# Attention's fill: the gate columns from position 128 on are transposed as three parts and subtracted after the transposes, and VectorE's early order is changed

**Profile.** How to read it: one execution, slowest core, us unless ns; L and a number is a source line. 1 busy time by engine, 2 the same in 40 slices (tenths; PEclk the granted TensorE clock), 3 DMA queues, 4 the chain that set the end, 5 groups by cost and what they waited for, 6 DMA issues and landing times. The chain is left out here.

```text
span 792.5 us, 16723 instructions
## 1 busy us (share of the span) xinstructions
PE 706.8 (89%) x4883; PEld 624.0 (79%) x4883; DVE 548.3 (69%) x1666; ACT 308.9 (39%) x781; POOL 331.6 (42%) x476
## 2 busy tenths in 40 slices
PE   4999999997358898987989989998999999999996
PEld 2899999995137784857787878974988899899996
DVE  6898999986677687877888665473645366456552
ACT  3443343341035160422544545541534255345440
POOL 4788787783013140411532525451415044151451
PEclk9999999998559899999999999999999999999999
DMA  9877777733452520332333454254645244451610
GB/s 204 216 218 206 213 207 219 214 107 116 111 172 81 175 64 36 105 96 81 122 106 98 120 162 166 62 185 159 211 141 182 59 139 155 136 183 43 206 36 19
DMA packets 102232, 109.57 MB, mean 138 GB/s; under 512 B 39341, under 2 KB 87086, under 8 KB 102160
## 3 DMA queue, kind: packets, MB, share of 16 engines
q1 hardware_dynamic: 91840, 88.21, 38.4%
q0 software_dynamic: 4080, 12.61, 4.9%
q10 hardware_dynamic: 6240, 7.86, 3.1%
HBM read 89.45 MB, written 20.02 MB: 138 GB/s over the span
## 5 line engine op out<-in xcount | busy, mean ns | idle before, releaser
L639 POOL TENSOR_TENSOR parts_w2l<-all_w,parts_w2h 128x320 fp32r<-128x320 f32 x128 | 112.0, 900 | 278.0 <-ACT parts_w2h L626 277.7
L713 DVE SCALAR_TENSOR_TENSOR l_hl<-bank,l_hh 128x384 fp32r<-128x384 f32 (+1 forms) x138 | 78.0, 566 | 95.9 <-ACT l_hh L709 93.4
L709 ACT ACTIVATE l_hh<-bank 128x384 fp32r<-128x384 f32 (+1 forms) x138 | 68.9, 499 | 133.7 <-PE bank L680 123.7
L676 PE MATMUL bank<-l_xh,parts_w1h 128*128 128x384 f32 x256 | 90.6, 354 | 10.7 <-DVE l_hl L713 9.7
L677 PE MATMUL bank<-l_xl,parts_w1h 128*128 128x384 f32 x256 | 87.0, 340 | 0.0
L678 PE MATMUL bank<-l_xh,parts_w1l 128*128 128x384 f32 x256 | 86.9, 340 | 0.0
L633 DVE TENSOR_TENSOR parts_w1l<-all_w,parts_w1h 128x384 fp32r<-128x384 f32 x128 | 77.6, 638 | 1.0 <-ACT parts_w1h L619 0.6
L700 PE MATMUL bank<-parts_w2h,l_hh 128*128 128x320 f32 x232 | 74.4, 321 | 0.7 <-DVE l_hl L713 0.5
L1507 PE MATMUL bank<-parts_w2h,l_hh 128*128 128x320 f32 x192 | 68.9, 359 | 3.3 <-issue 1.7
L702 PE MATMUL bank<-parts_w2h,l_hl 128*128 128x320 f32 x232 | 71.6, 309 | 0.0
L701 PE MATMUL bank<-parts_w2l,l_hh 128*128 128x320 f32 x232 | 71.5, 308 | 0.0
(11 more groups left out here) (270 smaller groups left out, 1694.0 us busy)
## 6 DMA issues: line engine op xcount, KB each, us to landing
all_w<-in_moe_w SPq DMA_DIRECT2D x16, 1024.0 KB, 5.6
all_w<-in_moe_w SPq DMA_DIRECT2D x10, 1280.0 KB
all_w<-in_moe_w SPq DMA_DIRECT2D x32, 256.0 KB, 6.3
all_w<-in_moe_w ACTq DMA_DIRECT2D x6, 1280.0 KB
att_kT<-in_kT SPq DMA_DIRECT2D x24, 256.0 KB, 2.8
att_qD<-in_qT SPq DMA_DIRECT2D x48, 128.0 KB, 3.2
att_qT<-in_qT SPq DMA_DIRECT2D x24, 256.0 KB, 3.2
rows<-parts_pad SPq DMA_DIRECT2D x8, 483.0 KB, 7.0
```

Source lines behind the costliest of these rows:

```text
L639: ops.tensor_tensor(sh.w2l[:, r, p, :], sh.w2[:, p, :], sh.w2h[:, r, p, :].bitcast(FP), ALU.subtract).then_inc(sh.w2_low, 1)
L676: T.matmul(dst, sh.w1h[:, r, k, f], xh[:, k, :], start=k == 0, stop=False)
L709: return nc.scalar.activation(hh, src, ACT.Relu)
L713: return nc.vector.scalar_tensor_tensor(hl, src, 0.0, hh.bitcast(FP), ALU.max, ALU.subtract)
```

**Timings so far.**

| what | value |
|---|---|
| time, median of three runs | 794.95 us |
| the profiled execution's own time, and its span | 794.18 us, 792.5 us |
| busy over the span: PE, DVE, POOL, ACT | 89%, 69%, 42%, 39% |
| mean granted TensorE clock over the span | 0.955 |
| PE busy, 0 to 10 us / 10 to 14 us | 0.70 us / 3.60 us |
| PE busy, 14 to 21.3 us | 5.40 of 7.30 us |
| PE busy, 40 to 70 us / 130 to 160 us | 29.83 us / 29.90 us |
| PE busy and granted clock, 190 to 220 us (routing) | 10.94 us, 0.52 |
| VectorE's scan that makes G | from 11.26 us, 1.75 us long |
| ten transposes of later columns on PE (L496, L497) | starts 16.90 to 17.46 us, 0.22 us each |
| chain that ended last: PE, DMA, all else | 27%, 2%, under 3% |

**Task.**

```python
def _attn_ref(q, k, v, i_gate, f_gate, o_gate):        # B, H, S, D = 4, 8, 768, 40
    for t in range(S):
        m_new = np.maximum(f_gate[:, :, t] + m, i_gate[:, :, t])
        f_stab = np.exp(f_gate[:, :, t] + m - m_new)
        i_stab = np.exp(i_gate[:, :, t] - m_new)
        m = m_new
        C = f_stab[:, :, None, None] * C + i_stab[:, :, None, None] * np.einsum('bhd,bhe->bhde', vt, kt)
        n = f_stab[:, :, None] * n + i_stab[:, :, None] * kt
        h_tilde = np.einsum('bhde,bhe->bhd', C, qt)
        denom = np.maximum(np.abs(np.einsum('bhd,bhd->bh', n, qt)[:, :, None]), 1.0)
        y[:, :, t] = sigmoid(o_gate[:, :, t]) * h_tilde / denom

def reference(...):
    x = attention output as rows, 3072 x 320
    x = _moe_ref(x, ...)            # 8 experts with a capacity, each token to one of them
    return _moe2_ref(x, ...)        # 8 experts, each token to its best one
```

**Modification.** For positions 128 to 767 VectorE no longer forms ig - m - G on the 96 partitions (two operations of 96x640). TensorE transposes ig, m and G for each of the five later chunks, fifteen transposes in place of ten, into the bank p_L. ScalarE copies the turned ig to colT and takes exp of the turned G; VectorE then subtracts the turned m and the turned G from colT, two operations of 128x160. The transposes stand right behind those of the first chunk, ahead of all steps, and the four filling matmuls between them are gone. VectorE's order changes too: the first remainder of the later G (part_rest(1, 0)) comes before the first log weights, the later columns come between the log weights and the weighted scores of step -1, and the second remainder (part_rest(1, 1)) comes behind the first weighted scores, no longer ahead of them. ScalarE takes the first later part between the first chunk's parts 0 and 1, and its second later part and the later columns ahead of the first exponentials.

```diff
@@ -121,8 +121,10 @@
         upto = [slice(0, (3 - i) * BH) for i in range(3)]
         gate = sb("gate", [3 * BH, 2, S])
         ig, fg = gate[:, 0, :], gate[:, 1, :]
-        m, lf, G, col, rm = (sb(x, [3 * BH, S]) for x in ("m", "lf", "G", "col", "rm"))
+        m, lf, G, rm = (sb(x, [3 * BH, S]) for x in ("m", "lf", "G", "rm"))
+        col = sb("col", [3 * BH, P])
         rest = [sb(f"rest{i}", [3 * BH, S]) for i in range(2)]
+        later = slice(BH, NC * BH)
         spans = [slice(0, P), slice(P, S)]
         G_parts = sb("G_parts", [3 * BH, S], BF)
         pick_row = sb("pick_row", [3 * BH, BH], BF)
...
@@ -279,7 +281,7 @@
 
             def step(c, k, last):
                 if k == UPC - 3:
-                    pool.wait_ge(colT_done, 2)
+                    pool.wait_ge(later_cols, 1)
                 if not (last and k + 3 >= UPC):
                     col_mask(c, k + 3)
                 if not (last and k + 2 >= UPC):
@@ -315,12 +317,18 @@
                 nc.scalar.activation(xT[:, 0:2, :].rearrange("p j t -> p (j t)"), p_L[:, 0:2 * P], ACT.Copy).then_inc(xT_done, 1)
                 nc.scalar.activation(xT[0:KT[2][1], 2, :], p_L[0:KT[2][1], 2 * P:3 * P], ACT.Copy).then_inc(xT_done, 1)
 
-            def gate_columns(n):
-
-                width = (BH, (NC - 1) * BH)[n]
-                act.wait_ge(gates_T, n + 1)
-                nc.scalar.activation(colT[:, n * BH:n * BH + width], p_T[:, n * BH:n * BH + width], ACT.Copy).then_inc(colT_done, 1)
-                nc.scalar.activation(eG[:, n * BH:n * BH + width], p_T[:, (NC + n) * BH:(NC + n) * BH + width], ACT.Exp).then_inc(eG_done, 1)
+            def first_columns():
+
+                act.wait_ge(gates_T, 1)
+                nc.scalar.activation(colT[:, 0:BH], p_T[:, 0:BH], ACT.Copy).then_inc(colT_done, 1)
+                nc.scalar.activation(eG[:, 0:BH], p_T[:, BH:2 * BH], ACT.Exp).then_inc(eG_done, 1)
+
+            def later_columns():
+
+                n = (NC - 1) * BH
+                act.wait_ge(gates_T, 2)
+                nc.scalar.activation(colT[:, later], p_L[:, 0:n], ACT.Copy).then_inc(cols_kept, 1)
+                nc.scalar.activation(eG[:, later], p_L[:, 2 * n:3 * n], ACT.Exp).then_inc(eG_done, 1)
 
             def gate_part(n, i):
 
@@ -329,7 +337,8 @@
                 else:
                     act.wait_ge(G_done, 1)
                 left = rest[i - 1] if i else G
-                nc.scalar.activation(G_parts[upto[i], spans[n]], left[upto[i], spans[n]], ACT.Copy).then_inc(part_done, 1)
+                nc.scalar.activation(G_parts[upto[i], spans[n]], left[upto[i], spans[n]],
+                                     ACT.Copy).then_inc(later_part if n else first_part, 1)
 
             def output_gates(c, b):
 
@@ -347,10 +356,8 @@
                     weights(c, k + 2)
                 if k >= 0 and k % 2 == 0:
                     copy_xT(c, k)
-                if k < 0:
-                    gate_part(1, k + 3)
                 if k == -1:
-                    gate_columns(1)
+                    gate_part(1, 2)
                 if k % 2 and not (last and k == UPC - 1):
                     output_gates(*((c + 1, 0) if k == UPC - 1 else (c, (k + 1) // 2)))
 
@@ -359,10 +366,12 @@
             nc.scalar.activation(qD[0:PW, :, :, 1, :].rearrange("p b r t -> p (b r) t"), ident[0:PW, :].unsqueeze(1).to_broadcast([PW, B * PB, P]),
                                  ACT.Copy, scale=0.0).then_inc(half_zeroed, 1)
             gate_part(0, 0)
+            gate_part(1, 0)
             gate_part(0, 1)
-            gate_columns(0)
+            first_columns()
             gate_part(0, 2)
-            gate_part(1, 0)
+            gate_part(1, 1)
+            later_columns()
             steps(act, step)
             copy_xT(NC - 1, UPC)
             routing_ends(nc, act, sh)
@@ -388,25 +397,33 @@
             dve.wait_ge(rm_done, 1)
             nc.vector.tensor_tensor_scan(G[:, :], rm[:, :], lf[:, :], 0.0, ALU.mult, ALU.add).then_inc(G_done, 1)
 
-            def columns(n):
-
-                t = spans[n]
-                nc.vector.tensor_tensor(col[:, t], ig[:, t], m[:, t], ALU.subtract).then_inc(col_half, 1)
+            def first_columns():
+
+                nc.vector.tensor_tensor(col[:, :], ig[:, 0:P], m[:, 0:P], ALU.subtract).then_inc(col_half, 1)
                 dve.wait_ge(G_done, 1)
-                dve.wait_ge(col_half, n + 1)
-                nc.vector.tensor_tensor(col[:, t], col[:, t], G[:, t], ALU.subtract).then_inc(col_done, 1)
+                dve.wait_ge(col_half, 1)
+                nc.vector.tensor_tensor(col[:, :], col[:, :], G[:, 0:P], ALU.subtract).then_inc(col_done, 1)
+
+            def later_columns():
+
+                n = (NC - 1) * BH
+                dve.wait_ge(cols_kept, 1)
+                dve.wait_ge(eG_done, 2)
+                nc.vector.tensor_tensor(colT[:, later], colT[:, later], p_L[:, n:2 * n], ALU.subtract).then_inc(later_half, 1)
+                dve.wait_ge(later_half, 1)
+                nc.vector.tensor_tensor(colT[:, later], colT[:, later], p_L[:, 2 * n:3 * n], ALU.subtract).then_inc(later_cols, 1)
 
             def part_rest(n, i):
 
                 rows, t = upto[i + 1], spans[n]
-                dve.wait_ge(part_done, 3 * n + i + 1)
+                dve.wait_ge(later_part if n else first_part, i + 1)
                 nc.vector.tensor_tensor(rest[i][rows, t], (rest[0] if i else G)[rows, t], G_parts[rows, t],
                                         ALU.subtract).then_inc(rest_done, 1)
 
-            columns(0)
+            first_columns()
             part_rest(0, 0)
             part_rest(0, 1)
-            columns(1)
+            part_rest(1, 0)
 
             def log_weights(c, k):
                 _, k, u = unit(c, k)
@@ -463,17 +480,16 @@
             def step(c, k, last):
                 if not (last and k + 2 >= UPC):
                     log_weights(c, k + 2)
-                if k < 0:
-                    part_rest(1, k + 2)
+                if k == -1:
+                    later_columns()
                 if not (last and k + 1 >= UPC) and k + 1 >= 0:
                     weighted_scores(c, k + 1)
+                if k == -1:
+                    part_rest(1, 1)
                 if k >= 0:
                     readout(c, k)
                     if k % 2:
                         keep_logits(c, k - 1)
-                if k == 0:
-                    dve.wait_ge(eG_done, 2)
-
             steps(dve, step)
             routing_codes(nc, dve, sh)
             keep_logits(NC - 1, UPC)
@@ -488,13 +504,18 @@
                     nc.tensor.matmul(bank_[:, :], sh.ones_b[:, :], sh.ones_b[:, :].unsqueeze(1).to_broadcast([P, HU, P]),
                                      start=True, stop=True)
 
-            def gate_transposes(n):
-
-                pe.wait_ge(col_done, n + 1)
-                for c in range(1, NC) if n else range(1):
-                    t = slice(c * P, (c + 1) * P)
-                    nc.tensor.transpose(p_T[:, c * BH:(c + 1) * BH], col[0:BH, t], ident[0:BH, 0:BH])
-                    mm = nc.tensor.transpose(p_T[:, (NC + c) * BH:(NC + c + 1) * BH], G[0:BH, t], ident[0:BH, 0:BH])
+            def first_transposes():
+
+                pe.wait_ge(col_done, 1)
+                nc.tensor.transpose(p_T[:, 0:BH], col[0:BH, :], ident[0:BH, 0:BH])
+                nc.tensor.transpose(p_T[:, BH:2 * BH], G[0:BH, 0:P], ident[0:BH, 0:BH]).then_inc(gates_T, 1)
+
+            def later_transposes():
+
+                for i, rows in enumerate((ig, m, G)):
+                    for c in range(1, NC):
+                        dst = p_L[:, (i * (NC - 1) + c - 1) * BH:(i * (NC - 1) + c) * BH]
+                        mm = nc.tensor.transpose(dst, rows[0:BH, c * P:(c + 1) * P], ident[0:BH, 0:BH])
                 mm.then_inc(gates_T, 1)
 
             def decay_rows(c, k):
@@ -561,17 +582,17 @@
 
             def step(c, k, last):
                 if k == UPC - 2:
-                    pe.wait_ge(part_done, 6)
+                    pe.wait_ge(later_part, 3)
                 if not (last and k + 2 >= UPC):
                     decay_rows(c, k + 2)
                 if not (last and k + 1 >= UPC) and k + 1 >= 0:
                     scores(c, k + 1)
                 if k == -1:
-                    pe.wait_ge(eG_done, 1)
-                    gate_transposes(1)
                     busy(4)
                 if k >= 0:
                     outputs(c, k)
+                    if k == 0:
+                        pe.wait_ge(later_cols, 1)
                     if k % 2 == 0:
                         x_transposes(c, k)
                     else:
@@ -581,11 +602,11 @@
             busy(9)
             pe.wait_ge(dg, 3)
             pe.wait_ge(G_done, 1)
-            gate_transposes(0)
-            busy(4)
+            first_transposes()
+            later_transposes()
             pe.wait_ge(zeroed, 1)
             pe.wait_ge(half_zeroed, 1)
-            pe.wait_ge(part_done, 3)
```

(5 more changed lines are left out.)

**Predicted.** VectorE was taken to set the pace in the fill until TensorE's first outputs, and TensorE, busy at full clock, from then on. Outputs starting 1.7 us earlier took 794.95 to 793.2 us, range 791.6 to 794.8.

**Outcome.** The kernel needs nearly the same time, 0.37% less.

The kernel after takes 792.04 us, the median of 20 executions (790.43 to 793.47); the kernel before takes 794.52 us (20 executions, 791.52 to 801.32). The ratio is 0.9963, with a 95% interval of 0.9947 to 0.9979: 2.9 us less (1.7 to 4.2). The medians alone differ by 2.5 us. The kernel before is also the more scattered one: three of its 20 executions took 799.89 to 801.32 us, and none of the kernel after is above 793.47.

A forecast was written before the change was run, and what follows sets the result against it.

The forecast's parts named there:

- The fill, step by step: Before TensorE's first outputs: log weights end near 16.7 us, weighted scores near 19.4, outputs start near 19.6 instead of 21.33.
- The remainder behind the scores opens a hole: Behind TensorE's first outputs: ScalarE's last wide part and third unit's exponential delayed, ending near 795.8 us; no separate chance given.
- Nothing of this is given back: After the first outputs: later units have slack on the other engines, so the 1.7 us reach the end whole.
- 794.95 minus 1.7 gives 793.2: Whole kernel: time before, 794.95 us, less the 1.7 us earlier start of the outputs, gives about 793.2 us.

The follow-up runs named there:

- the order alone: Kernel before with only VectorE's second later remainder moved behind the first weighted scores, wide column operations and ten transposes kept; 791.61 us, ratio 0.9964.
- filled and warmed variants: Kernel after with eight filling matmuls in the first expert's second product, 790.67 us; kernel after with TensorE's filling matmuls started near 3.5 us, 792.16 us.
- held by four fills: Kernel after with four 900-column VectorE fills ahead of the first weighted scores; 802.61 us with TensorE idle, 795.52 us with 18 more filling matmuls.
- warmed early: TensorE's filling matmuls started near 3.5 us: kernel before 794.44 us, kernel after 792.16, kernel before with only the second remainder moved 792.73.
- held by two fills: Kernel after with two 900-column fills on VectorE right ahead of the first weighted scores; 796.31 us, ratio 1.0015.

**Why the prediction was right about the start and wrong about the size.**

The main cause of the measured gain is that TensorE's first outputs start earlier, and with a shorter idle time ahead of them, because VectorE makes the second remainder (the subtraction for the last bf16 part of the later G) behind the first weighted scores and no longer ahead of them. In the traces the outputs start at 19.71 instead of 21.33 us and TensorE waits 0.57 instead of 1.54 us for the first weighted scores. With nothing but the remainder moved, the kernel took 791.61 us, as little as the whole change's 792.04. Through the attention a start counts one for one: in all ten traces of the kernels before and after and their variants in which the clock stayed full behind the outputs, the attention's last logits start 167.9 to 168.8 us behind the first outputs, for outputs that start anywhere from 19.24 to 23.62 us. Over the whole time it is less sharp. With 3.6 us of fills put ahead of the weighted scores and TensorE kept busy meanwhile, the outputs started at 23.62 us, 3.9 us later than in the kernel after, and the time was 795.52 us, 3.5 us more by the medians of two groups of runs and 2.3 us more by the ratios to the kernel before in each group (0.9992 against 0.9963).

**The fill, step by step: the ends right, one wait wrong.** The prediction had the first log weights end near 16.7 us, the exponential end near 17.9, the weighted values come near 18.4, the two subtractions end near 18.7, the weighted scores end near 19.4 and the outputs start near 19.6 us. Measured were 17.12, 17.91, 18.45, 18.70, 19.34 and 19.71 us. The exponential came out by luck: GpSimd's first mask took 1.79 us and was there at 16.40 us, not near 16.0, so the log weights ended 0.4 us late; and ScalarE, which the prediction had held by its wide part and the later columns, was through with these at 16.63 us and waited 0.58 us for the log weights. The two misses cancelled. The small subtractions took 0.31 and 0.32 us where 0.35 was estimated. Moving the remainder alone, with the wide column operations kept, brought the weighted scores from 20.29 to 18.75 us; in that trace the outputs still began only at 21.04 us, as TensorE was at half rate in the fill. With TensorE's filling matmuls begun at 3.24 us in all three kernels, the outputs came 10.07 us behind the start of the scan that makes G before, 8.65 us with the order alone and 8.16 us with the whole change: 1.42 us of the 1.91 us are the order's. The other 0.5 us are the three-part transposes', and the times don't resolve it (792.73 us with the order alone, 792.16 with the whole change).

**"The remainder behind the scores opens a hole": didn't happen.** This was the way to the other side. ScalarE's last wide part did come later and the third unit's exponential ran at 21.80 us, but TensorE ran on from 19.71 us without a gap until 28.4 us.

**"Nothing of this is given back": nearly.** Of 1.62 us at the outputs 1.35 us were left at the end of the attention. A part of the loss can be seen. In the kernel after, the chain of the second unit met GpSimd differently:

```profile
26.15 0.46 POOL L257 TENSOR_TENSOR att_wv<-att_v,att_W 128x164 f32<-128x164 f32 x1
26.16 0.48 DVE L466 SCALAR_TENSOR_TENSOR att_den<-att_num 128x4 f32<-128x4 f32 x1
26.57 0.46 POOL L264 TENSOR_TENSOR att_Cd<-att_C,att_eGl 128x164 f32<-128x164 f32 x1
26.67 0.39 DVE L468 TENSOR_SCALAR att_den<-att_den 128x4 f32<-128x4 f32 x1
...
28.72 0.54 PE L570 MATMUL bank<-all_ident,att_xs 128*128 128x128 f32 x3 [0.30 <-POOL att_xs L278]
```

The operation on 4 columns at 26.16 us took 0.48 us and ended as GpSimd's multiplication did; in the trace of before it came at the end of that multiplication and took 0.17 us. The chain then reached TensorE 0.30 us late, and 0.33 and 0.34 us late in the kernel after's filled and warmed variants, where the traces of before and of the order alone have no such wait. The Trainium skill ("SBUF — State Buffer", section "Who interferes with whom") says that a VectorE instruction with two inputs from SBUF contends with a GpSimd instruction that reads SBUF. The trace agrees here, and in the fill of before, where of two subtractions of 96x640 elements the one issued just ahead of GpSimd's first mask took 0.80 us and the one issued behind it 1.48 us. One row fits less well: in the kernel after, a remainder that began 0.08 us behind the first mask took only 0.81 us.

**"794.95 minus 1.7 gives 793.2": the step that failed.** The mechanism was right and the size of its one term was not: the sum put the whole fall at the 1.7 us by which the outputs start earlier, and took the clock behind them as given, at 1.00 as in the one trace of before. The time fell by 2.9 us (1.7 to 4.2) by the ratio and 2.5 us by the medians. The sum also started from 794.95 us, the median of three executions, where the median of twenty is 794.52. The clock is not given. With TensorE held idle ahead of the first outputs, 2.84 us in the trace, the granted clock was 0.58 and 0.57 in the two stretches from 22 to 30 us and the median was 802.61 us; with the same hold and TensorE busy it was 1.00 and 795.52 us. Over all runs, executions of 797 us and more (with a granted clock over the span of 0.936 to 0.952 wherever it was recorded, the kernels held by four fills aside) look as follows:

| kernels | idle ahead of the outputs, in the trace | executions of 797 us and more |
|---|---|---|
| before, four groups of runs | 1.54 us | 16 of 95 (11 above 799 us) |
| before, with filling matmuls near 267 us; before, warmed early | 0.29 us, at half rate in the fill; 1.53 us | 4 of 22 |
| after; order alone; both warmed early; after filled near 267 us | 0.57 us or less | 0 of 58 |
| after, held by two fills | none, at half rate in the fill | 5 of 12 |
| after, held by four fills, TensorE idle | 2.84 us | 9 of 12 (7 above 800 us) |
| after, held by four fills, TensorE filled | none | 0 of 12 |

So the change seems to have taken away a risk too, one that the trace of before doesn't show since that execution did not meet it. That idle time ahead of the outputs costs clock is shown for the long hold. That the 1.54 us in the kernel before cause its slow executions is argued from the counts alone: no slow execution of it was traced. The share in the mean can be bounded: the 20 executions of before average 795.35 us, and 794.43 without the three above 799 us, so 0.9 us of the mean difference of 3.4 us to the kernel after (791.94) come from these three, and 2.5 us are left. Pairs with the same edit on both sides give 1.5 us (filled near 267 us) and 2.3 us (warmed early) by their medians, 1.8 and 2.9 us by the ratios. So the effect without the rare executions is, by the medians and by this mean, some 1.5 to 2.5 us, which holds the 1.7 us of the prediction. What it has above 1.7 us stays open: the interval of the main result, 1.3 us to each side, just reaches 1.7 us.

**What was not the cause.** Three other explanations were tried. A later rise of the clock at the start of the kernel: with TensorE's filling matmuls begun at 3.24 us and at full rate before the first transposes, the kernel before stayed at 794.44 us with three of 12 executions above 802. The low stretch near 267 us: it makes 1.2 of the 1.6 us by which the two traces draw apart behind 245 us, about 6 us long before and 3 us after, but it was also long with the remainder moved and TensorE warmed early (clock 0.59 and 0.56 from 264 to 272 us, outputs from 20.18 us) and short in the kernel before warmed early (0.79 and 0.79, outputs from 21.30 us), so as far as the traces show it goes with the execution and not with the start. With it filled in both kernels 1.5 us by the medians and 1.8 by the ratios were left between them; the intervals don't exclude a small share. Anything of the change beside the start: with the start held the gain was gone (1.0015, interval 0.9994 to 1.0036), though the outputs then started at 22.55 us in the trace, 1.2 us later than before, and five of its 12 executions took 798.79 us and more.

The trace with the idle hold shows the clock's two levels: at 1.2 GHz the first output matmuls took 1.90 us, at 2.4 GHz 0.98 us, and the low level came with 2.84 us of idle time: the clock fell between 22 and 23 us, while TensorE still waited. The Trainium skill ("TensorE: Matmul & The Clock Gate", Part 1) tells of a clock gate that puts TensorE to half rate after idle time and back after sustained work, and these rows agree.

**What to carry to other kernels.**

An idle time of TensorE right ahead of its long busy stretch can have two prices: its length, and what the clock behind it loses in the executions in which it falls (802.61 us against 795.52 us here, at the same start). Read the second from many executions (their spread, and the granted clock of each), not from one profile, which may be one that was spared; and test it by filling the idle time at the same start. When work is moved, ask first which single operation stands ahead of the first result that the bottleneck waits for: one remainder moved behind it gave 1.4 of the 1.9 us at the start, and all that the times can show of the whole rewrite (ratios of 0.9964 and 0.9963).

**What the runs showed of the hardware.**

The granted clock in the profile's rows is 1.00 from the start of each trace until its first change is recorded, also where the matmuls run at half rate. With the order alone, the row of 16 to 18 us says 1.00 while the four score matmuls of 16.45 us take 1.90 us and not 1.08:

```profile
16.00:18.00 2.00, 2.00 (x11) 1.57 (x8) 2.00 (x3) 0.68 (x2) 1.52 (x1) 1.00 1.16 241
```

In a fill the length of a known matmul is the better clock: 0.427 or 0.213 us from start to start for 512 columns. By it TensorE came to full rate before 14 us in the traces of before and after, near 18.2 us with the order alone and only near 22.3 us with the start held, in kernels whose first 13 us are the same.
